# Attention value products in a fused fp32 kernel: one query tile with 128 columns each, or two query tiles together with 256

**Trace summary.** How to read it: one execution, slowest core, us unless ns; L and a number is a source line. 1 busy time by engine, 2 the same in 40 slices (tenths; PEclk the granted TensorE clock), 3 DMA queues, 4 the chain that set the end, 5 groups by cost and what they waited for, 6 DMA issues and landing times. The chain is left out here.

```text
span 1101.2 us, 51473 instructions
## 1 busy us (share of the span) xinstructions
PE 1005.2 (91%) x23136; PEld 729.8 (66%) x23136; DVE 580.9 (53%) x1288; ACT 435.7 (40%) x1219; POOL 323.8 (29%) x564
## 2 busy tenths in 40 slices
PE   4888877999999998999999898999999898999987
PEld 3666665667666786666766687666666787555566
DVE  6877862444346887234345787333335775210274
ACT  3766753322223565322223555422123554310165
POOL 4555553333333533123332444122322420000000
PEclk9999998999999999999999999899999998999989
DMA  7233332134122322112211231111110111000000
GB/s 241 73 109 94 110 102 80 39 94 126 48 68 61 94 62 73 32 45 65 67 42 50 86 99 54 58 41 48 41 48 24 50 57 41 21 1 1 1 13 25
DMA packets 47994, 68.38 MB, mean 62 GB/s; under 512 B 19744, under 2 KB 34848, under 8 KB 47776
## 3 DMA queue, kind: packets, MB, share of 16 engines
q1 hardware_dynamic: 47776, 65.09, 19.8%
HBM read 57.19 MB, written 7.86 MB: 59 GB/s over the span
## 5 line engine op out<-in xcount | busy, mean ns | idle before, releaser
L571 POOL TENSOR_TENSOR QI<-R,consts 128x256 f32<-128x256 f32 x180 | 135.0, 763 | 329.5 <-DVE R L793 309.5
L793 DVE COPY R<-PB 128x512 f32<-128x512 f32 (+1 forms) x147 | 95.4, 654 | 71.6 <-PE PB L1067 60.5
L666 ACT COPY R<-PB 128x512 f32<-128x512 f32 (+1 forms) x111 | 65.1, 586 | 151.8 <-PE PB L1067 145.2
L1354 PE MATMUL PB<-uf,W 128*128 128x384 f32 x320 | 112.4, 497 | 0.7 <-issue 0.7
L1386 PE MATMUL PB<-work,W 128*128 128x384 f32 x320 | 109.5, 493 | 0.0
L1059 PE MATMUL PB<-R 64*64 64x64 f32 x4032 | 85.0, 224 | 11.5 <-DVE UP L852 5.1
L1059 PEld LDWEIGHTS PB<-R 64*64 64x64 f32 x4032 | 70.7, 136 | 34.9 <-issue 22.2
L1354 PEld LDWEIGHTS PB<-uf,W 128*128 128x128 f32 x320 | 58.0, 189 | 46.3 <-issue 12.2
L1386 PEld LDWEIGHTS PB<-work,W 128*128 128x128 f32 x320 | 58.9, 190 | 37.5
L982 DVE TENSOR_SCALAR work<-PB 128x384 f32<-128x384 f32 x40 | 22.3, 558 | 115.5 <-PE PB L1361 60.2
L760 ACT COPY work<-PB 128x512 f32<-128x512 f32 (+3 forms) x128 | 53.4, 446 | 57.8 <-PE PB L1451 57.6
(11 more groups left out here) (155 smaller groups left out, 2073.1 us busy)
## 6 DMA issues: line engine op xcount, KB each, us to landing
EA<-ea_dram SPq DMA_DIRECT2D x48, 498.0 KB, 3.5
LA<-la_dram SPq DMA_DIRECT2D x48, 384.0 KB, 3.4
VT<-vt_dram SPq DMA_DIRECT2D x48, 80.0 KB, 3.0
x_mid_dram<-XO SPq DMA_DIRECT2D x192, 20.0 KB, 1.9
xs<-x_mid_dram SPq DMA_DIRECT2D x24, 160.0 KB, 3.4
out_dram<-work SPq DMA_DIRECT2D x24, 160.0 KB, 1.8
W<-w_dram SPq DMA_DIRECT2D x7, 320.0 KB, 4.4
W<-w_dram SPq DMA_DIRECT2D x1, 1280.0 KB, 8.4
```

The source lines that it names most:

```text
L571: nc.gpsimd.tensor_tensor(QI[j][:].rearrange("p (u g t) -> p u g t", u=2, g=2), src.rearrange("p u (g t) -> p u g t", g=2), eye3.unsqueeze ...
L666: freed(nc.scalar.copy(tile[:, 8 * C:8 * C + hi], ps[:, 1, 0:hi]), group, i)
L793: freed(nc.vector.tensor_copy(tile[:, lo:hi], PB[PLACE[group, i][0]][:, 0, lo:hi]), group, i)
L1354: mm = nc.tensor.matmul(b_[:, j, 0:HW], W1[:, f, lo:lo + P], uf[:, f, j * HW:(j + 1) * HW], start=(f == 0 and m % 2 == 0), stop=(f == 1 an ...
```

**Timings so far.**

| what | us |
|---|---|
| median of 3 runs | 1110.66 |
| lowest, highest | 1104.26, 1115.12 |
| the profiled execution: its time, its span | 1102.97, 1101.2 |
| TensorE (PE) busy | 1005.2 (91%) |
| VectorE (DVE) busy | 580.9 (53%) |
| ScalarE (ACT) busy | 435.7 (40%) |
| GpSimd (POOL) busy | 323.8 (29%) |

**Task.**

```
B, S, D, E, Hd = 4, 768, 320, 4, 64
for e in range(E):
    q = x @ wq[e];  k = x @ wk[e]
    scores = scale * (q @ k.transpose(0, 2, 1))
    scores = np.where(causal, -1e9, scores)          # upper triangle hidden
    a = np.exp(scores - scores.max(-1, keepdims=True))
    a /= a.sum(-1, keepdims=True) + 1e-09
    ye = a @ v @ wo[e]                                # v = x @ wv[e]
    out += mask_e[..., None] * w_e * ye               # two of four experts per token
```

**Patch.** Value products are formed once for two neighbouring query tiles (2m and 2m + 1) and one expert pair. For key blocks 0 to 2m one matmul with 256 columns serves both tiles; key block 2m + 1 is seen by the later tile only and keeps 128 columns. Only every second pair of units thus issues value products: those with v % 4 of 2 and 3. The outputs of the two tiles follow in two successive units. `aT` has a second half for the other tile, `work` grows from 10 to 14 times 768 columns, and `oT` and `ob` move ahead of `aT`, so that hidden rows from the fourth on, in place of the eighth, wait for the stores of the batch before. ScalarE copies the value products' result with 256 columns in place of 128.

```diff
 def av_steps(b, v):
-    return [("av", b, v)] if 0 <= v < UNITS else []
+    return [("av", b, v // 4, v % 2)] if 0 <= v < UNITS and v % 4 >= 2 else []

 def out_steps(b, v):
-    return [("out", b, v // 2)] if 0 <= v < UNITS and v % 2 == 1 else []
+    return [("out", b, (v - 1) // 2 - v % 4 // 3)] if 3 <= v <= UNITS and v % 4 in (3, 0) else []

 # unit_alone
-            + softmax_steps("exp", b, t, 0, 1) + turn_steps(b, t - 1, 1) + av_steps(b, t - 2) + out_steps(b, t - 4)
+            + softmax_steps("exp", b, t, 0, 1) + turn_steps(b, t - 1, 1) + av_steps(b, t - 2) + out_steps(b, t - 3)

 # tail_beside
-    return (turn_steps(b, v, 0) + [x0] + av_steps(b, v - 1) + [x1, z] + turn_steps(b, v, 1) + [x2] + out_steps(b, v - 2)
-            + [x3] + us[:2] + av_steps(b, v) + us[2:4] + out_steps(b, v) + us[4:])
+    return (turn_steps(b, v, 0) + [x0] + av_steps(b, v - 1) + [x1, z] + turn_steps(b, v, 1) + [x2, x3] + us[:2]
+            + av_steps(b, v) + us[2:4] + out_steps(b, v) + us[4:] + out_steps(b, v + 1))

 # buffers
-        work = sb("work", [P, NM * S])
-        h1 = work[:, :].rearrange("p (m t) -> p m t", m=NM)
+        work = sb("work", [P, 14 * S])
+        h1 = work[:, 0:NM * S].rearrange("p (m t) -> p m t", m=NM)
-        aT = work[:, NB * S:2 * NB * S].rearrange("p (j t) -> p j t", j=NB)
-        oT = work[:, 8 * S:8 * S + 4 * P].rearrange("p (x j t) -> p x j t", x=2, j=2)
-        ob = work[:, 8 * S + 4 * P:8 * S + 4 * P + OB_DEPTH * DM].rearrange("p (s n) -> p s n", s=OB_DEPTH)
+        oT = work[:, NB * S:NB * S + 4 * P].rearrange("p (x j t) -> p x j t", x=2, j=2)
+        ob = work[:, NB * S + 4 * P:NB * S + 4 * P + OB_DEPTH * DM].rearrange("p (s n) -> p s n", s=OB_DEPTH)
+        aT = work[:, 6 * S:14 * S].rearrange("p (x j t) -> p x j t", x=2, j=NB)

 # ScalarE and VectorE, "h"
-                        if args[0] >= 8:
+                        if args[0] >= NB:
                             sent(act, n)          # dve on VectorE

 # ScalarE
-                        freed(nc.scalar.copy(aT[:, 2 * (v % 2) + h, b0 * P:b0 * P + w], b_[:, 0:w]), *step)
+                        freed(nc.scalar.copy(aT[:, v // 2 % 2, 2 * (v % 2) + h, b0 * P:b0 * P + w], b_[:, 0:w]), *step)
-                        freed(nc.scalar.copy(oT[:, args[0] // 2 % 2, args[0] % 2, :], b_[:, 0:P]), *step)
+                        freed(nc.scalar.copy(oT[:, :, args[1], :], b_[:, 0:2 * P].rearrange("p (x t) -> p x t", x=2)), *step)

 # TensorE, "av"
-                    v = args[0]
-                    s, j = v // 2, v % 2
-                    for h in range(2):
-                        for b0 in range(0, s + 1, 4):
-                            is_out(pe, "turn", n, v, h, b0)
+                    m, j = args
+                    for v in (4 * m + j, 4 * m + 2 + j):
+                        for h in range(2):
+                            for last in turn_steps(n, v, h):
+                                is_out(pe, *last)
-                    for i in range(s + 1):
+                    for i in range(2 * m + 2):
+                        x0 = 0 if i <= 2 * m else 1
                         for h in range(2):
-                            col = (2 * j + h) * HD
-                            mm = nc.tensor.matmul(b_[HD * h:HD * h + HD, 0:P], vg[:, i, col:col + HD],
-                                                  aT[:, 2 * j + h, i * P:(i + 1) * P], start=(i == 0), stop=(i == s))
+                            col, tile = (2 * j + h) * HD, aT[:, x0:2, 2 * j + h, i * P:(i + 1) * P]
+                            to = b_[HD * h:HD * h + HD, x0 * P:2 * P].rearrange("p (x t) -> p x t", t=P)
+                            mm = nc.tensor.matmul(to, vg[:, i, col:col + HD], tile, start=(i == 0),
+                                                  stop=(i >= 2 * m), skip_group_check=True)

 # TensorE, "out"
-                        is_out(pe, "av", n, 2 * s + j)
+                        is_out(pe, "av", n, s // 2, j)
```

More of the change, by code:

```diff
@@ L1455, in _ @@
                     b_ = turn(*step)
-                    v = args[0]
-                    s, j = v // 2, v % 2
-                    for h in range(2):
-                        for b0 in range(0, s + 1, 4):
-                            is_out(pe, "turn", n, v, h, b0)
-                    if v == 0:
+                    m, j = args
[3 more added lines that the diff above has]
+                                is_out(pe, *last)
+                    if m == 0:
                         for i in range(NT // 2):
                             is_out(pe, "v", n, i)
-                    for i in range(s + 1):
+                    for i in range(2 * m + 2):
+                        x0 = 0 if i <= 2 * m else 1
                         for h in range(2):
-                            col = (2 * j + h) * HD
-                            mm = nc.tensor.matmul(b_[HD * h:HD * h + HD, 0:P], vg[:, i, col:col + HD],
-                                                  aT[:, 2 * j + h, i * P:(i + 1) * P], start=(i == 0), stop=(i == s))
+                            col, tile = (2 * j + h) * HD, aT[:, x0:2, 2 * j + h, i * P:(i + 1) * P]
+                            to = b_[HD * h:HD * h + HD, x0 * P:2 * P].rearrange("p (x t) -> p x t", t=P)
+                            mm = nc.tensor.matmul(to, vg[:, i, col:col + HD], tile, start=(i == 0),
+                                                  stop=(i >= 2 * m), skip_group_check=True)
                     filled(mm, *step)
```

**Effect.** Change in run time: +1.1%.

The changed kernel takes 1118.58 us (median of 6 runs, 1114.89 to 1120.81). The kernel before takes 1106.2 us (median of 6 runs, 1097.81 to 1115.12). The ratio is 1.0114, 95% interval 1.0073 to 1.0154: about 12.6 us slower (8.1 to 17.0). The forecast was 1106.5 us with a range of 1097 to 1117, so the time lies above the range, and on the side that got 12% of the chances.

What follows compares the result with a forecast made beforehand. TensorE was taken to bound the three stretches beside the recurrence, and a softmax-TensorE chain the last batch. 3 us less there and net 1 us less in the last batch gave about 4 us less, 1110.7 to 1106.5 us, range 1097 to 1117.

Steps and rivals of the forecast that it cites:

- TensorE bounds the stretches beside the recurrence: Three attention stretches beside the recurrence: TensorE, busy 73 of 80 and 79 of 88 us, bounds them; fewer value-product pairs save 3 us.
- The columns behind the last softmax: End of the last batch: four units' value-product columns come behind the last softmax, about 4.7 us, so 1.9 us more.
- Three us less in the last batch's body: Last batch: the chain passes the products of every second unit, which lose value products or an output; some 3 us less.
- The slower case: Beside the recurrence: 18 units losing about 1 us of filler each idle that long, near 1122 us; chance 0.12 slower by over 1%.
- The buffers and the earlier wait for stores: Waits for stores: they come earlier, but many microseconds after the stores, and should be met.
- The width: Value products: 336 pairs become 192, same columns; the 144 pairs gone save 8 to 45 ns each, 1.2 to 6.5 us.

**Why the prediction was wrong.**

**The main cause.** Call the stretch from a batch's first scores to the next mixing its body, and the stretch from there to the first hidden row, with the last two units' products in it, its end. The pairing moves the value products of each batch's fifth query tile from the body to the end. In an end TensorE is busy without a gap, 16.46 of 16.46 us, and each column counts in full: at the full clock 2.2, 2.2 and 2.1 us in the three batches beside the recurrence, and in the last batch, where no other work is left, 2.7 us; 9 us in all. With nothing but these columns added to its ends, the kernel before took 1.0125 times as long (1.0087 to 1.0163), 13.8 us more, at the same clock (0.9773 and 0.9769). The bodies, which got rid of the same 9 us, gave nothing back: with the changed order and these columns left out of the ends, the kernel still took 1.0077 times the time before (1.0048 to 1.0107), 8.5 us more. TensorE's idle time in the three bodies was 40.0 us there and 40.2 us in the changed kernel, against 32.6 us before.

How the 12.6 us divide is an estimate. Runs of one kernel that were granted 0.01 less of the clock took about 6 us more. By that the lower clock of the kernel without the moved columns (0.9678 against 0.9769) is 5 to 6 us of its 8.5, and some 3 us remain (0 to 7). With the 9 us of the ends that makes 12 us. By the measured times alone, leaving the moved columns out brought back 4 us of the 12.6, with an uncertainty of some 5 us.

**TensorE bounds the stretches beside the recurrence: wrong for the use made of it, and the step that failed first.** The forecast took from 73 busy of 80 us and 79 of 88 us that 3 us of TensorE's time saved there would shorten them. The saving in work was real: the value products' busy time fell from 51.0 to 47.3 us, 3.7 us, inside the forecast's 1.2 to 6.5 us. But the rest of those stretches is waiting for other engines, and value products stood as filler ahead of such waits. TensorE's idle time in the three bodies rose from 32.6 to 40.2 us, 3 us of the rise ahead of the output products, which now wait for ScalarE's copies of transposed weights. With the pairing kept for the first four query tiles only, all ends as before, the kernel still took 1.0096 times as long (1.0066 to 1.0126).

**The columns behind the last softmax: right in kind, counted in one batch of four.** The forecast put 1.9 us at the end of the last batch. It measured 2.7 us: the products went from 2.84 to 4.97 us, and the outputs behind them now wait 0.56 us for ScalarE's copy of the value products, which the forecast had held to be off the path. The same columns move into the ends of the other three batches. This term, 6.5 us, was missing from the sum, and it is the largest single miss.

**Three us less in the last batch's body: did not come.** The forecast took products off the chain at every second unit. From the first scores to the last transposes of that batch the kernel took 47.64 us before and 47.54 us after. The last two units, which both lost 1.31 us of value products, kept their lengths, from one unit's scores to the next 5.18 and 5.19 us, and 6.40 and 6.39 us from the last scores to the last transposes: there the wait for VectorE's scaling grew from 0.85 to 2.22 us. Of the earlier ones the third unit did get shorter, from 3.37 to 2.60 us, but the fifth, which now holds doubled products of 1.55 us, went from 3.68 to 4.59 us: what one unit saved, another paid.

**The size of the miss.** The forecast subtracted 4.2 us from 1110.7 us, the median of the three runs known then; six runs put the kernel before at 1106.2 us. Forecast and measured change are therefore 16.8 us apart, 4.2 less against 12.6 more, and the high starting value hid 4 to 5 us of it. The steps above make up 13: 3 us and 2.9 us that did not come, 0.8 us more at the last end, 6.5 us at the other three. The rest is not assigned; waits in the bodies and the lower clock would both fit.

**The slower case: named, and near.** The forecast's rival was that units without value products leave TensorE idle with nothing back, near 1122 us (1106.5 us and 18 units of 1 us would be 1124.5). Part of what came is this mechanism: the bodies gave nothing back for 9 us of work taken out. That this work turned up in the ends and cost 9 us there, the rival did not have. That the time came near its number is partly luck.

**The buffers and the earlier wait for stores: right as far as tried.** They were forecast to cost nothing, and with the old order on the new buffers the ratio was 0.9993 (0.9959 to 1.0027).

**The width: right that it is worth little.** The same order with two products of 128 columns in place of each of 256 took 1.0121 times the time before (1.0065 to 1.0177), no different from the change. The trace prices them nearly by the column: 48 products behind the last softmax take 2.84 us with 24 blocks of 128 columns, one for each pair, and 4.97 us with 44 such blocks, which is 118 and 113 ns a block, both at a granted clock of 1.00. The Trainium skill, "TensorE: Matmul & The Clock Gate", section "Wait — 56ns, not 53.3ns?", puts the cost of a warm matmul at its columns over the clock and a fixed 2.5 ns or so. The trace agrees in kind: with nearly half the instructions for each block, a block takes a few ns less, here 5.

**What stays open.** Why paired kernels were granted a lower clock is not settled. Each set against the runs of the kernel before that were made beside it, the two that kept the old order lay 0.0015 and 0.0004 above it. The three others with wide products lay 0.0037 to 0.0091 below it (the change itself, 0.9718, whose own runs of the kernel before have no clock on record, lay 0.0021 and 0.0051 under the kernel before in two other groups of runs), and the one with the new order and 128 columns 0.0004 below, in 4 runs. Only the 0.0091, of the changed kernel without the columns moved to the ends, is far outside the scatter of the means, 0.001 to 0.003 each. More waiting of TensorE in the bodies goes with this, but the kernel with 128 columns waited as much. Of the 13.8 us that the loaded ends cost, the trace of that kernel shows 8.9 us in its ends. And the two halves of the pairing do not add up: pairing the first four tiles alone cost 10.6 us and the last two alone 16.7 us, where both together cost 12.6 us.

**What to carry to other kernels.**

Merging work of two loop steps into one delays the first step's share, and what is delayed at the loop's last step lands behind everything else: count the end of every repetition, also where the end is overlapped with the next stage. When the engine in question is 90% busy, ask of each piece taken out whether it stood before a wait; there it was filler, and here its time came back as idle time. Leaving the last pair of a batch unmerged was not enough by itself here: that kernel took 1.0096 times the time before.

**What the runs showed of the hardware.**

The granted clock differs from run to run in the same program: in 19 runs on one chip the kernel before was granted 0.963 to 0.980, and the first 185 us, identical in both programs, took 183.4 us at 0.96 in one profile and 188.3 us at 0.92 in the other. A difference of 1% between two kernels could not be read from two profiles alone; lengths of gap-free stretches times their granted clock agreed to 0.1 or 0.2 us from kernel to kernel (14.8, 14.8 and 12.9 us before; 14.9, 14.9 and 13.0 us with the same ends in another kernel), and the 2.1 to 2.2 us of the ends rest on those. A whole run's time times its mean clock is less safe: within one kernel a run granted 0.01 less of the clock took 6.0 us more (4.4 to 7.5, over 80 runs), not the 11 us of that product, so it flatters the kernel with the lower clock.
